# An empty first pass in TensorE's attention loop, and unused products in the waits of the drain

### Which function is being tuned?

```python
# attention: q, k, v (4, 8, 768, 64), mem_k, mem_v (4, 8, 8, 64)
for c in range(nc):                        # chunks of 32 queries, 16 keys left, 8 right, 8 memory keys
    scores = scale * np.matmul(q_c, k_full.transpose(0, 1, 3, 2))
    a = softmax(scores)
    out[:, :, c_start:c_end] = np.matmul(a, v_full)
# soft mixture of experts: x (3072, 512), phi (512, 32), w1 (8, 512, 1024), w2 (8, 1024, 512)
logits = x @ phi
d = softmax over the tokens of logits
slot_input = d.T @ x
slot_out[e] = np.maximum(slot_input[e] @ w1[e], 0.0) @ w2[e]
c = softmax over the slots of logits
x = c @ slot_out
# output block: w_in (512, 1024), w_out (1024, 512)
h = x @ w_in
solu = h * softmax(h)
return (layernorm(solu) * g_ln) @ w_out
```

### What does the change do?

TensorE's loop gets ten passes in place of nine. The counter is now `n`, and `k` comes from it as `(n * 15) // 16`: 0, 0, 1, 2, ..., 8. The condition on the first scores becomes `(n + 7) % 16 >= 8`, true for n from 1 to 8, so that the pass with n = 0 does none of its parts. The helper `turning` moves up and gets the PSUM bank as an argument; it is called at four new places between the logits and the experts' products, six products in all. The later calls are as they were.

```diff
+            def turning(bank, times):
+
+                for _ in range(times):
+                    pe.matmul(psum[:, bank, 0:2 * P], ident, fixed[:, 0:2 * P], start=True, stop=True)
+
...
-            with pe.Fori(0, 9) as k:
-
+            with pe.Fori(0, 10) as n:
+
+                k = (n * 15) // 16
                 m = (k * 15 + 7) // 16
...
-                with pe.If(k < 8):
+                with pe.If((n + 7) % 16 >= 8):
                     pe.wait_ge(kw_set, 2)
                     scores(0)
...
             last.then_inc(lt_mm, 1)
+            turning(0, 2)
             turn_logits(B, G + XT_AHEAD)
             pe.wait_ge(x_kept, G)
             pe.wait_ge(max_spread, 1)
             pe.matmul(psum[0:QR, 4, 0:NQ * B], fold[0:QR, 0:QR], nm12[0:QR].rearrange("p q b -> p (q b)"),
                       start=True, stop=True).then_inc(max_mm, 1)
+            turning(0, 1)
             pe.wait_ge(d_out, B)
...
             pe.matmul(psum[:, 4, NS:2 * NS], ones[0:QR, :], foldt[0:QR, :], start=True, stop=True).then_inc(tot_mm, 1)
+            turning(0, 2)
             pe.wait_ge(joined, B - 1)
...
             last.then_inc(slotT_mm, 1)
+            turning(2, 1)
             pe.wait_ge(slotT_out, 1)
...
-            def turning(times):
-
-                for _ in range(times):
-                    pe.matmul(psum[:, 7, 0:2 * P], ident, fixed[:, 0:2 * P], start=True, stop=True)
-
...
-                    turning(3)
+                    turning(7, 3)
```

More of the change, by code:

```diff
@@ L879, in _ @@
                     if n == 2 * E - 1 and c % (FC1 // 2) == 0:
-                        turning(1 + 2 * (c // (FC1 // 2)))
+                        turning(7, 1 + 2 * (c // (FC1 // 2)))
                         pe.wait_ge(w_last[c // (FC1 // 2)], 16)
@@ L885, in _ @@
                 last.then_inc(w_used, 1)
-            turning(2)
+            turning(7, 2)
             pe.wait_ge(y2_out, 1)
@@ L892, in _ @@
             last.then_inc(so_mm, 1)
-            turning(1)
+            turning(7, 1)
             pe.wait_ge(so_out, 1)
@@ L941, in tile @@
                     if isinstance(i, int) and i == 1:
-                        turning(9)
+                        turning(7, 9)
                     pe.wait_ge(uc_ready, i)
```

### What does the profiler show before the change?

One profiled execution on the slowest core, in us unless ns is written; L12 is line 12 of the kernel. 1 busy time (PEld: TensorE's weight loads), 2 busy tenths in 40 slices (PEclk: granted clock), 3 DMA queues, 4 the chain that ended last, 5 costly groups with the idle time before them and its releaser, 6 DMA issues.

```text
span 343.4 us, 11283 instructions
## 1 busy us (share of the span) xinstructions
PE 304.1 (89%) x4630; PEld 224.3 (65%) x4630; DVE 183.0 (53%) x296; ACT 156.3 (46%) x264; POOL 91.9 (27%) x229
## 2 busy tenths in 40 slices
PE   1377788888889799999978999999999999999996
PEld 1356666665665323534556888888888888888884
DVE  0356365554743483001697577566756765766540
ACT  1034236355443311400664665665566556655641
POOL 3233354343411000000032224223322432243230
PEclk9999699999999889999999999999999999999999
DMA  7899999999979999999300000100110010001001
GB/s 303 316 319 365 421 361 423 410 388 420 391 253 412 428 407 424 422 420 399 144 0 31 33 31 31 61 31 31 42 49 31 31 59 33 31 31 61 31 31 61
DMA packets 15470, 70.06 MB, mean 204 GB/s; under 512 B 1632, under 2 KB 1760, under 8 KB 14048
## 3 DMA queue, kind: packets, MB, share of 16 engines
q1 hardware_dynamic: 15456, 69.87, 52.0%
HBM read 63.58 MB, written 6.29 MB: 203 GB/s over the span
## 4 chain that ended last, share of the span: by engine, by line
PE 78%; DMA 6%; DVE 5%; issue 5%; ACT 3%; POOL 1%; ACTq 0%; DVEq 0%; POOLq 0%
PE psum L932 37%; DMA qk<-in_qk_dram 6%; PE psum L948 6%; PE psum L664 5%; PE psum L841 5%; PE psum L883 4%; PE psum L706 4%; PE psum L748 3%; PE psum L691 3%; PE psum L913 3%; PE psum L728 2%; PE psum L672 2%; PE psum L868 2%; DVE Wl L598 1%; PE psum L816 1%
## 5 line engine op out<-in xcount | busy, mean ns | idle before, releaser
L932 PE MATMUL psum<-Wh,utH 128*128 128x512 f32 x192 | 77.1, 401 | 2.7 <-DVE utL L590 2.7
L932 PE MATMUL psum<-Wl,utH 128*128 128x512 f32 x192 | 75.0, 391 | 0.0
L932 PE MATMUL psum<-Wh,utL 128*128 128x512 f32 x192 | 74.8, 389 | 0.0
L590 DVE TENSOR_TENSOR utL<-psum,utH 128x512 fp32r<-128x512 f32 x48 | 33.1, 691 | 52.5 <-ACT utH L457 52.5
L441 ACT ACTIVATE e_sb<-psum,negmax 128x1024 f32<-128x1024 f32 x24 | 26.8, 1116 | 39.2 <-DVE negmax L610 39.2
L932 PEld LDWEIGHTS psum<-Wh,utH 128*128 128x128 f32 x192 | 36.1, 188 | 10.1 <-DVE utL L590 3.5
L932 PEld LDWEIGHTS psum<-Wl,utH 128*128 128x128 f32 x192 | 36.0, 188 | 7.7
L932 PEld LDWEIGHTS psum<-Wh,utL 128*128 128x128 f32 x192 | 36.2, 188 | 6.7
L479 DVE TENSOR_REDUCE nmax<-psum 128x12 f32<-128x768 f32 x16 | 15.3, 958 | 38.1 <-PE psum L664 38.1
L664 PE MATMUL psum<-kW,qk 64*32 64x64 f32 x1536 | 20.5, 246 | 16.6 <-issue 8.9
L355 POOL TENSOR_TENSOR st<-ssq,cst 128x1 f32<-128x1 f32 x24 | 4.9, 205 | 103.4 <-ACT junk L461 103.4
(11 more groups left out here) (118 smaller groups left out, 423.4 us busy)
## 6 DMA issues: line engine op xcount, KB each, us to landing
ring<-in_w_dram SPq DMA_DIRECT2D x32, 512.0 KB, 7.4
qk<-in_qk_dram SPq DMA_DIRECT2D x16, 784.0 KB, 6.5
vW<-in_v_dram SPq DMA_DIRECT2D x16, 780.0 KB, 5.9
slot<-in_w_dram SPq DMA_DIRECT2D x6, 2048.0 KB, 11.7
out_dram<-o_sb SPq DMA_DIRECT2D x24, 256.0 KB, 2.0
ring<-in_w_dram SPq DMA_DIRECT2D x1, 2048.0 KB, 13.0
slot<-in_w_dram SPq DMA_DIRECT2D x2, 1024.0 KB, 9.6
w_in_sb<-in_w_in_dram SPq DMA_DIRECT2D x2, 1024.0 KB, 12.9
```

What stands on the lines that cost most here:

```text
L590: dve.tensor_tensor(utL[:, pp, cs, :].rearrange("p c t -> p (c t)"), psum[:, 4 + half, :], utH[:, pp, cs, :].bitcast(F32).rearrange("p c t ...
L932: last = pe.matmul(psum[:, 6 + p, :], a[:, p, c, :], w[:, c, :], start=(c == 0 and a is utH and w is Wh), stop=(c == FC2 - 1 and w is Wl))
```

### What were the times without the change?

| | |
|---|---|
| time, median of 3 runs | 346.16 us (345.07 to 346.52) |
| profiled execution, its time and its span | 345.37 us, 343.4 us |
| TensorE busy | 304.1 us (89%) |
| VectorE, ScalarE, GpSimd busy | 183.0, 156.3, 91.9 us |
| chain that ended last | TensorE 78%, DMA 6%, VectorE 5%, issue 5%, ScalarE 3% |
| moved by DMA | 70.06 MB, queues 52.0% of the span |
| granted clock of TensorE, mean | 0.98 |

### What did the forecast say?

It took the DMA queues, at 90 per cent share or more from the second slice until 163 us, to limit the start's gain. Sum: 346.2 - 1 (start) - 1.3 (drain) = 343.9; predicted 343.8 us, range 341.0 to 347.3.

### What happened to the run time?

Slower: a run takes 1.3% more time than it did.

The changed kernel takes 350.72 us (median of 4, 349.58 to 352.89), the kernel before 346.23 us (345.07 to 346.52): ratio 1.0127, 95% interval 1.0081 to 1.0173, slower by 4.5 us.

The account below looks back on a forecast made before the run.

Parts of the forecast that it names:

- 1 us at the start: Loop start, before the second scores: estimated gain of 1 of 3.24 us, the DMA limiting what passes; mechanism credited with 0.6.
- 1.3 in the drain: Drain between logits and experts' products: 60 per cent of 2.15 us taken, since the idle time is not filled wholly.
- 3.24: TensorE's issue held 3.24 us between first and second scores, attributed to the loop's first jump back.
- 2.15: Drain: net gain of 2.15 us if the clock holds, from up to 3.2 lost against 1.05 added.
- an empty pass would take that jump while the first transfer is still landing: Loop start: the first jump back, thought to hold 3.24 us, would be hidden behind the first transfer; credited with 0.6.
- let the DMA swallow two thirds of it: Start: gain passes only as far as the busy DMA gets its orders earlier, estimated at 1 of 3.24 us.
- 1.05 us of added work: Drain: six added products, about 0.5 us each, lengthen the path by 1.05 us, the rest filling idle time.
- up to 3.2 us back from the clock: Drain at full clock: about 1.7 us saved in the slot products and 1.5 in the ring products.
- the weights land a few us early: After the drain: weight transfers seem to land a few us ahead of their products, so the drain's gain should pass.
- The way to slower that was thought strongest: Drain: clock falls anyway, six products at half rate, about 2.6 us bare, start gives nothing: 348.8 us; slower overall 0.14.

### Why was the prediction wrong, and in which steps?

The prediction was 343.8 us, faster, from 346.2 less 1 us at the start and 1.3 in the drain (the sum gives 343.9; both terms whole, 3.24 and 2.15, would give 340.8 and not about 342). Measured were 350.7, slower by 1.3%.

**The main cause.** The empty pass makes TensorE's sequencer take both of the loop's long jumps over code that has not yet run, one right behind the other, before any work. They take 5.88 and 7.08 us, where the median of the same two jumps is some 70 ns. The first scores start at 15.77 us for 7.72, and the order for the third pair's q and k, which waits for them, goes out at 17.41 for 9.38. With the empty pass alone the kernel took 353.5 us against 347.7 (ratio 1.0141, interval 1.0024 to 1.0257); with the same counter formula and no empty pass it took 347.2 against 347.7 (ratio 1.0003), and with the products alone 346.3 against 347.7 (0.9970, interval 0.9925 to 1.0015).

**The step that failed: "an empty pass would take that jump while the first transfer is still landing".** It failed twice. First, the 3.24 us in which the chain of before waits ahead of the second scores were not the loop's jump back, which never took more than 0.23 us:

```profile
L752 PEldq COMPARE_BRANCH  x9: 67/208/230, 13.9 to 105.8; - x9
```

Some 2.4 of them, from 11.34 us on, were the end of a forward jump over the loop's second half, 4.82 us long from 8.9 us on; with the first scores written ahead of the loop the second scores came at 10.77 us in place of 14.59. Second, there was no room. The windows were ready at 7.7 us before, and the first jump alone had already filled 1.0 to 5.7 of it. The sequencer's own branches stood in the trace of the kernel before and would have shown both: a second jump of 4.8 us behind one that ends at 5.7 ends at 10.5, by that estimate 2.8 us later than the first scores started. It came out worse, since the second jump took 7.08 us there. So the first jump stayed hidden by the transfer, while the second, which before ran half behind the softmax of the first scores, kept TensorE from windows that were ready at 8.4 us.

The Trainium skill, "Runtime: NRT & Kernel Launch", section "Instruction fetch mechanics", says that a taken branch whose target lies outside the window of pages that is loaded forces a DMA fetch of the target page before execution goes on. The traces agree that such a branch is dear once (4.3 to 7.1 us) and cheap after (0.07 us), and the instruction queue q8 shows four packets, 0.07 MB, in the first 20 us and none from 20 to 110 us, before as after: one during the first long jump and two during the second. With the first scores ahead of the loop none came before 15 us, and the first came between 15.0 and 15.5, during that kernel's long jump (12.0 to 17.8). That the jumps wait for these packets fits, and no run shows it by itself; the profile does not say which engine's code they carry.

**What is missing in the sum: a late start is not made up.** The prediction asked only what an earlier start could gain, and let the DMA swallow two thirds of it, being busy at 90 per cent or more from the second slice on (the DMA row of the profile before has 80 in the second slice and 70 in the twelfth). No run here shows a gain from an earlier start. A later start is passed on whole: in the profiled executions 4.9 us at the second scores (19.52 for 14.59) are 6.2 at the fourth (29.95 for 23.77), and from the fourth scores to the end of the span it takes 320.9 us after and 319.6 before. In all eight kernels that remainder is 319 to 321.5 us, so within some 2 us the whole loss stands ahead of the fourth scores. On the way it wanders: 8.4 us at the drain (122.39 for 113.97), where the products for one batch's logits had taken 3.43 us against 1.93 at the full clock; but the kernel with the products alone, whose loop is that of before, came to the drain 2.8 us late too (116.76). By what path the delay is passed on is not settled. With the empty pass and 3 MB of weights ordered into the idle 8 us the kernel took 351.7 us against 345.5, and with the same weights ordered early and no empty pass 353.6 against 345.5, because the third pair's q and k then came at 22.75 us. So this filling has a cost of its own, at least as large as that of the pass, and what the idle DMA costs by itself stays open.

**The drain was right in kind and size, and too high in what passes.** Forecast were 1.05 us of added work and up to 3.2 us back from the clock, 2.15 net, of which the sum took 1.3 in case the clock did not hold. It held: measured on TensorE, from the transposed logits to the first product with w2, were 2.2 (28.66 us to 26.45), with the clock at 1.00 in place of 0.53. Forecast was also that this would pass to the end because the weights land a few us early. That failed in part: TensorE now waits 0.16 and 0.84 us for weights, and 0.9 us of the 2.2 is left at the output stage. In the kernel with the products alone it was the same 0.9, and its time was 346.3 us against 347.7, an interval that reaches from 2.6 us faster to 0.5 slower. The scatter is nearly as large: in the six kernels without the products that stretch to the output stage took 52.6 to 53.7 us, with them 52.6 twice.

**The way to slower that was thought strongest**, 348.8 us, named the wrong place. It had the six products run at half rate and 2.6 us of them lie bare, with the start giving nothing. The clock held in the drain, and the loss came from the start, for which the prediction had no way to cost time.

### What carries over to other kernels?

Before you warm a loop's code, read the sequencer's branches: each jump over code that has not yet run is paid once, and a warming pass adds up all of them in one place. By these numbers it could pay only if the idle time ahead of the first work held their sum and not just the longest; no run here shows one that pays. Put a delay at the start of a pipeline whose loads wait for its first products at about its full length: here 4.1 us at the second scores cost 4.9 us of the time with the empty pass alone, and 4.9 us cost 4.5 with the products' gain in it. And let unused products fill a wait only as far as the next stage's data is there.

### What did the runs show of the hardware?

A taken branch over a large part of the loop that had not yet run held TensorE's sequencer for 4.3 to 7.1 us in all eight kernels; the one taken right behind another was the longest, 6.9 to 7.1 us in three kernels, against 4.3 to 5.9 us where the first scores lay between. Which branch is dear is no property of the branch: with the first scores moved ahead of the loop, one that took 0.21 us took 5.78. With unused products in the waits of the drain the granted clock stayed at 1.00 where, without them, 1.13 us of idle time was followed by 0.53, that is 1.2 of 2.4 GHz, and in both kernels that have them the slot products took 1.93 us and the ring products 7.07 and 7.08. In the six without them the ring products always took longer, 8.42 to 8.77 us; but in three of these (the formula alone, the first scores ahead of the loop, the pass with the early pieces) the slot products ran in 1.93 us all the same, so that the clock did not fall right behind those 1.13 us each time.
